# A new order of the on-chip buffers in a fused attention and two-MoE kernel

### Which function is being tuned?

```python
def reference(q, k, v, n_global, n_local, moe_*, moe2_*):   # all float32
    # 1. attention, q k v (2, 8, 768, 64); keep = 8 first keys, or the last 96 keys
    a = softmax(q @ k.T / 8 - slope[h] * dist, masked by keep) @ v
    x = a.transpose(0, 2, 1, 3).reshape(1536, 512)
    # 2. gated layer, w_gate w_val (512, 1536), w_out (1536, 512)
    xn = x / sqrt(mean(x * x) + 1e-6) * rms_g
    x = (silu(xn @ w_gate) * (xn @ w_val)) @ w_out
    # 3. noisy top-2 of 8 experts, w1 (8, 512, 1024), w2 (8, 1024, 512)
    z = x @ w_gate2 + log1p(exp(x @ w_noise)) * noise
    out = sum over the top 2 experts e of softmax(top-2 z)[e] * relu(x @ w1[e]) @ w2[e]
```

### What was edited?

Only the order in which buffers get their addresses. The 128-byte table `ecol` comes first, then the attention's inputs with `stage`, `XN`, `HT` and `act_b` over them, then `xT`, `ident`, the weights and the rest. Which buffers share bytes stays as it was, as do all instructions, sizes and waits. Worked out from the sizes, the remainders of the start addresses by 512 are:

| buffer | before | after |
|---|---|---|
| rawv, rawq, rawk, stage, XN, HT, act_b | 256 | 256 |
| xT, ident, W, W_mid, early, W_end, and the attention's buffers in W_mid | 128 | 256 |

```diff
         banks = ctx.enter_context(nc.psum_tensor("banks", [P, 8, 512], F32))
         bank = [banks[:, i, :] for i in range(8)]
+        ecol = sb("ecol", [P, GT, E])
+        att = ExitStack()
+        rawv = sb("rawv", [P, 2, QT, 2, D], F32, att)
+        rawq = sb("rawq", [P, 2, QT, 2, D], F32, att)
+        rawk = sb("rawk", [P, 2, QT, 2, D], F32, att)
...
+        att.close()
+
+        stage = sb("stage", [P, 2, PIECE])
+        XN = sb("XN", [P, 2 * KC * GN], F32R)
+        HT = sb("HT", [P, 2, 2, GN], F32R)
+        act_b = sb("act_b", [P, 2, GN])
         xT = sb("xT", [P, HP, B * S])
         ident = sb("ident", [P, P])
...
-        ecol = sb("ecol", [P, GT, E])
...
-        att = ExitStack()
-        rawv = sb("rawv", [P, 2, QT, 2, D], F32, att)
...
-        stage = sb("stage", [P, 2, PIECE])
-        XN = sb("XN", [P, 2 * KC * GN], F32R)
-        HT = sb("HT", [P, 2, 2, GN], F32R)
-        act_b = sb("act_b", [P, 2, GN])
```

More of the change, by code:

```diff
@@ L74, in attention_moe_kernel @@
         bank = [banks[:, i, :] for i in range(8)]
+        ecol = sb("ecol", [P, GT, E])
[3 more added lines that the diff above has]
+        rawk = sb("rawk", [P, 2, QT, 2, D], F32, att)
+        lims_i = sb("lims_i", [P, 2, 2], I32, att)
+        lims = sb("lims", [P, 2], F32, att)
+        fits = sb("fits", [P, 1], F32, att)
+        banded = sb("banded", [P, 1], I32, att)
+        dense = ExitStack()
+        d_rel = sb("d_rel", [P, S], F32, dense)
+        d_keep = sb("d_keep", [P, S], F32, dense)
+        d_prob = sb("d_prob", [P, S], F32, dense)
+        d_pT = sb("d_pT", [P, QT, P], F32, dense)
+        d_kT = sb("d_kT", [D, S], F32, dense)
+        d_qT = sb("d_qT", [D, P], F32, dense)
+        d_sum = sb("d_sum", [P, 8], F32, dense)
+        dense.close()
+        att.close()
[3 more added lines that the diff above has]
+        act_b = sb("act_b", [P, 2, GN])
         xT = sb("xT", [P, HP, B * S])
```

### What did one profiled run look like?

The page is one execution under the profiler, slowest core; times in us unless marked ns, Lnnn a source line. Parts: engine busy times, 40 slices in busy tenths (PEclk is TensorE's granted clock), DMA queues, the critical chain, the costliest instruction groups (busy, mean ns, idle before and its releaser), DMA issues.

```text
span 782.0 us, 11550 instructions
## 1 busy us (share of the span) xinstructions
PE 758.8 (97%) x4218; PEld 613.9 (79%) x4218; DVE 375.7 (48%) x851; ACT 324.1 (41%) x637; POOL 205.7 (26%) x267
## 2 busy tenths in 40 slices
PE   7999999999999999999999999999999999999994
PEld 5666557887878887788888887798898989898883
DVE  5777866542625235343245662545253455454331
ACT  5788864333242223341135541444242444443321
POOL 5478830000000400003200234332243422242421
PEclk9999999999999999999999999999999999999998
DMA  8768405400010000100333365446164374655221
GB/s 187 209 170 273 116 3 164 152 10 1 1 54 1 2 0 1 54 1 0 108 106 126 93 178 106 121 116 180 23 188 107 99 196 125 162 158 140 46 51 23
DMA packets 76380, 75.30 MB, mean 96 GB/s; under 512 B 46302, under 2 KB 53982, under 8 KB 76320
## 3 DMA queue, kind: packets, MB, share of 16 engines
q1 hardware_dynamic: 68272, 61.64, 26.6%
q0 software_dynamic: 7760, 12.89, 8.8%
q10 hardware_dynamic: 288, 0.00, 0.0%
HBM read 62.32 MB, written 13.75 MB: 97 GB/s over the span
## 4 chain that ended last, share of the span: by engine, by line
PE 87%; DVE 5%; DMA 2%; SPq 2%; issue 1%; ACT 1%; POOL 1%; DVEq 0%; ACTq 0%
PE banks L513 26%; PE banks L544 13%; PE banks L1047 11%; PE banks L1068 10%; PE banks L1110 8%; PE banks L1076 4%; PE banks L1089 4%; PE banks L1722 2%; PE banks L1702 2%; PE banks L1687 1%; SPq L1530 1%; PE banks L1037 1%; DMA rawv<-in_v_dram 1%; DMA rawk<-in_k_dram 1%; PE banks L1668 1%
## 5 line engine op out<-in xcount | busy, mean ns | idle before, releaser
L513 PE MATMUL banks<-XN,W_mid 128*128 128x512 f32 x552 | 134.5, 396 | 0.0
L513 PEld LDWEIGHTS banks<-XN,W_mid 128*128 128x128 f32 x552 | 103.5, 188 | 25.5 <-issue 1.0
L406 POOL DMA_INDIRECT slots<-entry,slot_x x24 | 23.9, 996 | 268.3 <-DVE slot_x L835 261.9
L1068 PE MATMUL banks<-W_mid,XN 128*128 128x512 f32 x240 | 72.2, 399 | 0.0
L513 PE MATMUL banks<-XN,W 128*128 128x512 f32 x288 | 70.5, 397 | 0.0
L513 PEld LDWEIGHTS banks<-XN,W 128*128 128x128 f32 x288 | 53.4, 188 | 14.4 <-issue 2.0
L650 ACT ACTIVATE HT<-act_b 128x512 fp32r<-128x512 f32 x36 | 22.8, 634 | 94.4 <-DVE act_b L756 86.3
L1110 PE MATMUL banks<-W_mid,XN 128*128 128x512 f32 x180 | 56.5, 406 | 0.0
L1606 POOL TENSOR_TENSOR prob<-prob,rinv 128x512 f32<-128x512 f32 (+1 forms) x47 | 47.5, 1010 | 32.5 <-DVE rinv L1909 32.3
L754 DVE TENSOR_TENSOR act_b<-act_b,banks 128x512 f32<-128x512 f32 x36 | 24.7, 686 | 64.5 <-ACT act_b L643 61.4
L934 POOL DMA_INDIRECT out_dram<-xT x16 | 25.5, 1596 | 102.0 <-DVE xT L1249 83.1
(11 more groups left out here) (228 smaller groups left out, 1417.6 us busy)
## 6 DMA issues: line engine op xcount, KB each, us to landing
stage<-in_moe_w_dram SPq DMA_DIRECT2D x64, 512.0 KB, 3.9
rawv<-in_v_dram SPq DMA_DIRECT2D x16, 192.0 KB, 3.3
out_dram<-zrow SPq DMA_DIRECT2D x1, 3072.0 KB, 12.8
moe_rows<-xT SPq DMA_DIRECT2D x12, 256.0 KB, 2.5
rawq<-in_q_dram SPq DMA_DIRECT2D x14, 192.0 KB, 3.2
rawk<-in_k_dram SPq DMA_DIRECT2D x14, 192.0 KB, 3.8
stage<-in_moe_w_gate_dram SPq DMA_DIRECT2D x4, 512.0 KB, 3.6
stage<-in_moe_w_val_dram SPq DMA_DIRECT2D x4, 512.0 KB, 3.8
```

The lines of the kernel that those rows point to most:

```text
L513: last = nc.tensor.matmul(bank[2 * kind + n % 2][:], up_weight(kind, hw, k, c), xn[:, hx, k, :], start=(m == 0 and k == 0), stop=(m == 2 a ...
L1068: last = nc.tensor.matmul(bank[5 + t][:], he_pair[:, k, hh, t * P:(t + 1) * P], w2_part(e, hw, k), start=(q == 1), stop=(q == 24))
```

### How long did it take before?

| | |
|---|---|
| time, median of 3 runs | 784.44 us (783.23 to 786.66) |
| profiled execution: its time, its span | 783.9 us, 782.0 us |
| TensorE busy (PE) | 758.8 us, 97% of the span |
| weight loads (PEld, overlap PE) | 613.9 us |
| VectorE (DVE), ScalarE (ACT), GpSimd (POOL) | 375.7, 324.1, 205.7 us |
| DMA | 75.30 MB, mean 96 GB/s; busy share 0.79 and 0.81 in the first two stretches of 40 us |
| granted clock of TensorE | 1.00 in every stretch, 0.97 in the last 82 us |

### What was expected?

The prediction took TensorE to bound the kernel, put 0 us on its products and a small gain on transfers: 784.4 - 0.6 = 783.8 us, with a range of 780.3 to 787.3 us.

### What happened to the run time?

New time over old: 0.9883, so faster.

The changed kernel takes 775.38 us (median of 4 runs, 774.51 to 776.25); the kernel before took 785.55 us beside it (783.23 to 787.7). The ratio is 0.9883, 95% interval 0.9855 to 0.9911: faster by 1.2%. The profiled execution took 775.65 us, with a span of 773.8 us where it was 782.0.

The account below looks back on a forecast made before the run.

Parts of the forecast that it names:

- That TensorE bounds the kernel: Whole kernel: TensorE holds 87% of the chain that ended last, about 680 of 782 us.
- That the pace doesn't hang on the remainder, so 0 us for the products: Lines 513, 544 and 1076: 2.80 us for 12 products whatever the operands' remainders, so the change gains 0 us there.
- The transfers, under 1 us together: Transfers touching moved buffers: 0.3 us gained for each shifted copy on the chain, about 0.5 us from less crowding.
- the tenth that was assumed: Moved transfers: whole 256-byte starts were supposed to make them a tenth cheaper.
- The way to the other side: Products with all operands at 256 lose 0.7%, 4.8 us over 680 us, giving 789.2 us; chance of slower by over 0.5%: 0.08.

### Why was the prediction wrong?

The forecast was 783.8 us with a range of 780.3 to 787.3 and a chance of 0.80 for no change that matters. The kernel took 775.38 us.

**The cause.** A product on TensorE, with its weight load, took longer when the start addresses of its two operands left different remainders on division by 256. Before, the activation buffers XN and HT started on a multiple of 256 and all weights 128 bytes past one; after, all start on a multiple of 256. With that, 12 products of 512 columns went from 2.80 to 2.72 us. The gated layer has 36 chunks with 24 such products of line 513 (weights and XN) and 12 of line 544 (HT and weights): by the typical pieces (24: 5.60 to 5.44 us, 12: 2.80 to 2.72 us) that is 36 x (0.16 + 0.08) = 8.6 us. The stage got shorter by 7.6 us as measured, since pieces next to other work and the long runs gained less (a run of 48 went from 11.14 to 10.88 us, and not by 0.32 us). The stretch of the experts and the end gave another 1.2 us, where the products with XN got faster (pieces of 18 of line 1068 from 4.17 to 4.11 us, pieces of 12 of line 1110 from 2.79 to 2.75 us). That it is the relation of the two and nothing else of the new order is shown from five sides. Beside 784.85 us for the kernel before, moving the one 128-byte table to the front alone gave 776.1 us; putting all large buffers at 128 gave 777.6 us; the changed order with the weights pushed back to 128 gave 785.15 us; and weights at 256 with XN and HT at 128 gave 787.07 us. With HT alone moved 128 bytes off in the changed kernel, line 544 went back to 2.80 us and line 513 to 5.48 us for 24 only, and the kernel took 779.31 us.

**That TensorE bounds the kernel** was right, and it is why a change of pace of up to 2.9% in one stage came through in full: TensorE was busy 309.96 of the 310 us from 110 to 420 us before, and the stage's 7.6 us are nearly the 8.2 us between the two profiled executions (the medians differ by 10.2 us).

**That the pace doesn't hang on the remainder, so 0 us for the products**, is the step that failed. It rested on three kinds of products that each took 2.80 us for 12: XN past weights, weights past HT, and line 1076, taken to have both operands at 128. The first two are the same case, one operand at 256 and one at 128 with the parts exchanged, and can't speak against a relation. The third would have been the only one that could, but the piece that was read for it is no such case. It is the one run of line 1076 whose gathered rows lie in HT, at 256, against weights at 128: the trace names W and HT as its operands. So all three were pairs with different remainders, and none was a pair with equal ones. That piece took 2.80 us before, 2.73 after the change and with all at 128, and 2.79 with HT alone moved off. The 11 other runs of line 1076 before, with rows in `W_end` and both operands at 128, took 2.73 to 2.76 us in nine cases, 2.79 once, and 3.02 for the first of them. They showed the faster pace already, against 2.79 us of line 1110 with mixed operands, in the very kernel before. Line 1047, again with both at 128, took 11.51 us for 96 products of 256 columns: 119.9 ns each, 13 ns over the 106.7 ns of 256 columns at 2.4 GHz, where line 513 took 233.3 ns, 20 ns over its 213.3 ns. After the change line 513 takes 226.7 ns, which is 13 ns over as well. The comparison of what is left over the columns was open to a reader of the trace before and would have given 36 chunks x 36 products x 6.7 ns = 8.7 us.

**The transfers, under 1 us together**, were a gain of the right sign, smaller than the tenth that was assumed, and it didn't show in the time. The shifted values (240 KB) took 2.8 us with their buffer at 128, in three kernels, and 2.7 us in the five where it starts on a multiple of 256; the rows written to DRAM from `xT` 2.5 and 2.4 us by the same split. But the attention ended 0.6 us later than before in the profiled executions. Among the eight kernels its end lies between 115.5 and 118.2 us; the granted clock in the first 40 us also varied, from 0.91 (after) to 1.00 (before). A term of 0.1 us for each transfer can't be told from that.

**The way to the other side** that was named, a pace that hangs on how the operands lie to one another, was the mechanism, with the sign turned round. It was priced as a loss of 0.7% once both lie at 256, taken from two rows that differ by 0.02 us; it was a gain of 2.9%. Nothing in the rows gave the loss: both are line 513, with the same two buffers. The kinds of product that already had equal remainders, lines 1047 and 1076 with rows in `W_end`, spoke for the gain. A theory that is good enough to be named as a risk has to be tried on the trace in both directions.

The Trainium skill's page "TensorE: Matmul & The Clock Gate", section "Step-by-step: what each phase is for", says that TensorE's reads of SBUF go through two independent read ports, one for the streaming operand and one for the weights. By that alone the two operands' addresses could be chosen freely; the runs here show that they can't (310.0 against 302.4 us in the gated layer), whatever the place is where the two reads meet, which no run here shows.

### What carries over to other kernels?

Where TensorE is busy nearly all the time and each product loads new weights, start the stationary and the moving operand at the same remainder by 256: here it is 2.9% of a float32r product of 512 columns and 2.4% of the gated layer (310.0 to 302.4 us), for one 128-byte table moved. Other types and a stationary operand that stays for several products were not tried. For the products neither the absolute remainder nor the place matters: 128 with 128 was as fast as 256 with 256, 2.72 us for 12. (The kernel with all at 128 took 1.5 us more than the one with all at 256; its loads of the attention's inputs were slower.) To see it in a trace, take for each kind of product the typical start-to-start time, subtract the columns at the granted clock, and compare what is left between kinds whose operands lie differently; take the median of the pieces, never one of them, and read each piece's operands from the trace: one line of source can read different buffers from one run to the next.

### What did the runs show of the hardware that was not expected?

- A difference of 64 or 128 bytes by 256 between a product's operands costs 6.7 ns for each product of 512 columns (233.3 against 226.7 ns, line 544; 2.80 us for 12 at either difference); a difference of 256 by 512 costs nothing in the experts' lines (4.11 and 2.75 us, as after the change).
- The cost is not spread evenly. In a run of 24 of line 513 with different remainders the products start 229 and 237 or 238 ns apart by turns; with equal ones all are 226 or 227 ns apart.
- The same difference costs less elsewhere: 12 products of line 1110 went from 2.79 to 2.75 us, and 18 of line 1068 from 4.17 to 4.11 us, 3.3 ns each. The slow pace is nearly that of line 513 (232.5 and 231.7 against 233.3 ns a product); it is the fast one that stays 2 to 3 ns above 226.7 ns. Why is open.
- With HT apart from the weights, products that don't touch HT (line 513) lost 0.03 to 0.04 us in 24, from 5.44 to 5.47 and 5.48 us. In a run in whose first half no other engine worked, nearly all of the loss lay in the first eight products behind line 544. So it doesn't need other engines' writes to HT; how the pace of one line carries over into the next was not tried.
- Transfers with an on-chip buffer that starts 128 bytes past a multiple of 256 took a little longer than the same ones on a multiple of 256, by the medians of all eight kernels: the shifted values 2.8 against 2.7 us, rows from `xT` to DRAM 2.5 against 2.4 us, the loads into `rawv` 3.7 and 4.2 against 3.3 to 3.4 us. The single pieces into `early` vary too much to tell (the last two: 7.1, 7.6, 7.8 against 6.4 to 7.2 us). After the change:

```profile
va<-rawv SPq DMA_DIRECT2D x8, 240.0 KB, 2.7
early<-in_moe_w_gate_dram SPq DMA_DIRECT2D x2, 512.0 KB, 5.2
early<-in_moe_w_out_dram SPq DMA_DIRECT2D x2, 512.0 KB, 7.2
```

  (DMA issues after: out<-in, queue, count, KB each, us from issue to landing; 2.8, 5.6 and 7.1 us before.)
